# The third turn of a tile between the two halves of its value products, and its copy ahead of x

**Profiler page.** The page is one execution under the profiler, slowest core; times in us unless marked ns, Lnnn a source line. Parts: engine busy times, 40 slices in busy tenths (PEclk is TensorE's granted clock), DMA queues, the critical chain, the costliest instruction groups (busy, mean ns, idle before and its releaser), DMA issues.

```text
span 1054.5 us, 16773 instructions
## 1 busy us (share of the span) xinstructions
PE 1040.7 (99%) x6164; PEld 860.0 (82%) x6164; DVE 792.0 (75%) x1145; ACT 598.2 (57%) x985; POOL 197.4 (19%) x196
## 2 busy tenths in 40 slices
PE   7999999999999999999999999999999999999998
PEld 6878877888888888888888888888888888888887
DVE  4159888989989988998998998986663655736660
ACT  4357887877877977877787788822123111411111
POOL 4603332211212222221321312200012001200000
PEclk9999999999999999999999999999999999999999
DMA  9969986211211411321141140154552346323412
GB/s 295 262 162 224 239 212 229 64 41 40 85 45 45 151 53 55 91 88 62 52 134 45 45 175 1 70 202 179 208 207 83 140 150 246 153 100 140 148 62 80
DMA packets 132271, 133.52 MB, mean 127 GB/s; under 512 B 91517, under 2 KB 111997, under 8 KB 126845
## 3 DMA queue, kind: packets, MB, share of 16 engines
q1 hardware_dynamic: 130492, 129.72, 38.1%
q10 hardware_dynamic: 1728, 3.15, 0.9%
HBM read 98.24 MB, written 34.60 MB: 126 GB/s over the span
## 4 chain that ended last, share of the span: by engine, by line
PE 96%; DMA 2%; ACT 1%; DVE 1%; issue 0%; SPq 0%; ACTq 0%; DVEq 0%
PE banks L263 25%; PE banks L1633 25%; PE banks L1693 21%; PE banks L1729 6%; PE banks L1711 6%; PE banks L772 4%; PE banks L791 2%; PE banks L841 2%; PE banks L828 2%; PE banks L819 1%; DMA ring<-second_mlp_products_dram 1%; PE banks L761 1%; DMA w_raw<-in_moe_w 1%; PE banks L805 0%; ACT probs L559 0%
## 5 line engine op out<-in xcount | busy, mean ns | idle before, releaser
L263 PE MATMUL banks<-x_hi,weights 128*128 128x512 f32 x768 | 251.6, 390 | 0.0
L1633 PE MATMUL banks<-g_hi,weights 128*128 128x512 f32 x768 | 251.1, 389 | 0.0
L1693 PE MATMUL banks<-weights,ring 128*128 128x512 f32 x1008 | 232.4, 389 | 0.3 <-DMA ring<-second_mlp_products_dram 0.3
L1693 PEld LDWEIGHTS banks<-weights,ring 128*128 128x128 f32 x1008 | 189.1, 188 | 40.0 <-DMA ring<-second_mlp_products_dram 0.7
L263 PEld LDWEIGHTS banks<-x_hi,weights 128*128 128x128 f32 x768 | 144.2, 188 | 30.0
L1633 PEld LDWEIGHTS banks<-g_hi,weights 128*128 128x128 f32 x768 | 144.1, 188 | 30.0
L263 PE MATMUL banks<-x_lo,weights 128*128 128x512 f32 x384 | 149.4, 389 | 0.0
L1633 PE MATMUL banks<-g_lo,weights 128*128 128x512 f32 x384 | 149.4, 389 | 0.0
L1556 DVE TENSOR_TENSOR a<-a,banks 128x512 f32<-128x512 f32 x84 | 57.8, 688 | 64.2 <-PE banks L1693 63.4
L1556 DVE TENSOR_TENSOR b<-b,banks 128x512 f32<-128x512 f32 x84 | 57.5, 685 | 61.4 <-PE banks L1693 61.4
L1475 DVE SCALAR_TENSOR_TENSOR sq<-sq,bcoef,habs 128x512 f32<-128x512 f32 x96 | 78.1, 813 | 32.5 <-ACT sq L1283 31.9
(11 more groups left out here) (124 smaller groups left out, 1576.2 us busy)
## 6 DMA issues: line engine op xcount, KB each, us to landing
ring<-second_mlp_products_dram SPq DMA_DIRECT2D x24, 1792.0 KB, 7.3
v_sb<-in_v SPq DMA_DIRECT2D x44, 160.0 KB
qk_sb<-in_q SPq DMA_DIRECT2D x24, 256.0 KB, 3.7
x_transposed_dram<-y_sb SPq DMA_DIRECT2D x6, 1024.0 KB, 7.3
x_raw<-x_transposed_dram SPq DMA_DIRECT2D x5, 1024.0 KB, 6.4
w_raw<-in_moe_w SPq DMA_DIRECT2D x8, 512.0 KB, 4.6
raw_w<-in_moe_w_in SPq DMA_DIRECT2D x16, 256.0 KB, 3.4
raw_w<-in_moe_w_out SPq DMA_DIRECT2D x16, 256.0 KB, 3.6
```

The source lines that it names most:

```text
L263: last = nc.tensor.matmul(to[:, :], slot[:, m, a, cols], x[:, c, :], start=c == 0 and n == 0, stop=c == KC - 1 and n == 2)
L1633: last = nc.tensor.matmul(bank[4 + c][:, :], slot[:, m, a, cols], g[:, m % G_BUFS, :], start=m == 0 and n == 0, stop=m == SLOTS - 1 and n ...
L1693: last = nc.tensor.matmul(to[:, :], w[:, c, a, RING_OF[n], :], x[:, c, :], start=c == 0 and i == 0, stop=c == 1 and i == 2)
```

**Old kernel.**

| what | before |
|---|---|
| median of three runs | 1057.38 us |
| the profiled execution, its span | 1056.32 us, 1054.5 us |
| PE busy, share of the span | 1040.7 us, 99% |
| DVE busy | 792.0 us, 75% |
| ACT busy | 598.2 us, 57% |
| granted PE clock | full in all 40 slices of the span |
| chain that ended last: PE | 96% |
| one copy of turned queries, of turned keys (ACT) | 0.49 us, 0.61 us |
| tiles that turn (18 of 24) | from 71.96 us to about 150.8 us |

**Reference program.**

```python
# q, k, v: (4, 8, 768, 64); 8 memory keys; chunks of 32 queries, 16 keys to the left, 8 to the right
scores = scale * np.matmul(q_c, k_full.transpose(0, 1, 3, 2))
scores = scores - np.max(scores, axis=-1, keepdims=True)
a = np.exp(scores)
a = a / (np.sum(a, axis=-1, keepdims=True) + 1e-09)
out[:, :, c_start:c_end] = np.matmul(a, v_full)
...
x = attn_out, 3072 tokens x 512
h = x @ w_in                       # 512 -> 2048
g = P(h) / Q(h)                    # a cubic over a quadratic in |h|
x = g @ w_out                      # 2048 -> 512
out = ((x @ w1) * (x @ w2)) @ w3 @ w_out2
```

**Change tried.** The third turn of a tile is put between the products of the two windows of values. On ScalarE its copy is put ahead of the copy of x.

```diff
@@ scalar engine, tile_step
             if not last or pos < TPB - 2:
                 exp(*after(b, pos, 2))
+            if not last:
+                for c in TURNS[pos % 3][2:3]:
+                    copy_turned(b + 1, pos // 3, c)
             if keep:
                 keep_xT(b, pos)
             else:
                 copy_xT(b, pos)
-            if not last:
-                for c in TURNS[pos % 3][2:3]:
-                    copy_turned(b + 1, pos // 3, c)
             if not keep:
                 store_x(b, pos)
@@ tensor engine
-        def pv(b, pos):
+        def pv(b, pos, w):
 
             t, u = TPB * b + pos, pos % V_BUFS
-            pe.wait_ge(v_loaded[u], v_count(b, pos))
-            pe.wait_ge(xt_ready, t + 1)
-            pe.wait_ge(pT_ready, 2 * t + 2)
-            for w in range(2):
-                for h in range(H):
-                    e, at = D * (h % 2), h // 2 * P + w * WIN
-                    last = nc.tensor.matmul(bank[6][e:e + D, at:at + WIN], v_sb[0:KEYS, u, w, h * D:(h + 1) * D],
-                                            pT[0:KEYS, h, w * WIN:(w + 1) * WIN], start=True, stop=True)
-            last.then_inc(pv_done, 1)
+            if w == 0:
+                pe.wait_ge(v_loaded[u], v_count(b, pos))
+                pe.wait_ge(xt_ready, t + 1)
+                pe.wait_ge(pT_ready, 2 * t + 2)
+            for h in range(H):
+                e, at = D * (h % 2), h // 2 * P + w * WIN
+                last = nc.tensor.matmul(bank[6][e:e + D, at:at + WIN], v_sb[0:KEYS, u, w, h * D:(h + 1) * D],
+                                        pT[0:KEYS, h, w * WIN:(w + 1) * WIN], start=True, stop=True)
+            if w == 1:
+                last.then_inc(pv_done, 1)
...
-            pv(b, pos)
+            pv(b, pos, 0)
             for n in turns[2:3]:
                 turn(*n)
+            pv(b, pos, 1)
```

**Forecast.** The tensor engine was taken to bound the kernel between about 72 and 150 us. Terms of -0.6, +2.0, +1.2 and +1.4 us summed to +4.0, taken as +3.1: 1060.5 us, 8 times in 10 between 1057.3 and 1063.5.

**Outcome.** Run time stayed within half a per cent, up by 0.35%.

The changed kernel took 1060.23 us in the median (five runs, 1059.3 to 1060.72), the kernel before 1057.11 us (five runs, 1055.4 to 1057.43). The ratio is 1.0035 with a 95% interval of 1.0025 to 1.0046, so the change costs 2.6 to 4.9 us (1057.11 x 0.0025 and x 0.0046).

A forecast was written before the change was run, and what follows sets the result against it.

The forecast's parts named there:

- PE bounds these tiles, so what it loses there moves the end: Between about 72 and 150 us: the tensor engine is 99% busy and later stages have no slack to absorb its losses.
- 0.9 us off its sum: Whole kernel: +4.0 us taken as +3.1 us, for partly overlapping waits and the last batch's softmax wait possibly swallowing some.
- The third turn waits for the copy of the second: Twelve tiles with a third turn: it writes the second's bank; about 0.22 us in six, 0.11 us in six, +2.0 us.
- Changing between turns and values: Twelve tiles: a turn takes 0.51 us to the next start before values, 0.41 us before transposes; +1.2 us.
- x is copied later, and in the tiles behind a store the second turn waits for it: Last six turning tiles: ScalarE's store (0.34 us) precedes the probabilities' copy; four tiles lose another 0.35 us, +1.4 us.
- The next first turn no longer waits: Next tile's first turn: its wait for the third turn's copy, behind x's, goes; 0.12 us in about five tiles, -0.6 us.
- The rival that ScalarE's order is the cost: Turning tiles: cost from ScalarE copying x later; PE's order alone nearly free, 1057 to 1058 us; no chance given.

**Why the prediction was right, and where its sum was not.**

**The main cause.** The change costs 2.6 to 4.9 us (ratio 1.0035, interval 1.0025 to 1.0046), mainly because it cuts the value products of twelve tiles in two on the tensor engine (PE), which has no gaps to spare; it puts the tile's third turn, the transpose of a piece of the next batch's queries or keys, between them. A run of value products costs about 0.15 us once besides 0.03 us for each product (32, 24, 16 and 8 of them took 1.08, 0.85, 0.62 and 0.38 us to the next start), and a turn followed by values costs 0.09 us more than one followed by transposes (0.48 against 0.39 us with queries, 0.50 against 0.41 us with keys). That is 0.24 us in a tile with queries. In one with keys it is 0.28 us, since the transposes behind the values take 0.03 us more as well (0.91 against 0.88 us). In twelve tiles this makes 3.1 us of the 4.7 us that the 18 turning tiles lost in the trace (78.86 to 83.58 us). It was shown in two ways: with the third turn behind three quarters of the values, where nothing waits for a copy, tiles with queries and with keys still took 4.62 and 4.66 us where the kernel before took 4.38; and with one more break in the same work they took 4.95 and 5.11 us instead of the 4.65 and 4.81 us of the changed kernel.

The Trainium skill, page "TensorEngine Tiling (Array Packing)", section "Key Properties", says that changing the tiling mode, not just the tile, drains the engine. The trace agrees in that the value products (shape 96*64) and the turns (128*128 or 96*128) pay at each border, while a turn followed by the transposes of probabilities (128*96) goes on after 0.39 or 0.41 us. The page names no price; here it is 0.15 us per run. Which tiling mode each of them runs in stands in no view, and that the drain is the mechanism behind this price no run here shows.

**Point by point.**

- *PE bounds these tiles, so what it loses there moves the end.* Right. Of the 4.72 us lost by the nineteenth tile nothing came back: tiles 19 to 23 took 24.42 us before and 24.40 us after. The prediction had taken 0.9 us off its sum, in part because a wait for the softmax in the last batch might swallow some. That step failed: the wait is 1.50 us before and 1.51 us after; what PE waits for there came later by as much as PE did.
- *The third turn waits for the copy of the second: 0.11 us with queries, 0.22 us with keys, 2.0 us in all.* The mechanism was right, the size too large: 0.03 and 0.15 us, 1.1 us in all. The step that failed was to take half of the values as half of 1.08 us. Half a run takes 0.62 us to the next start, so the turn comes later by itself.
- *Changing between turns and values: 0.1 us, twelve times, 1.2 us.* Too small; this is the term of the main cause, 3.1 us. The prediction saw the turn's side of it (0.51 against 0.41 us to the next start) and missed that the values pay too, because before the change no tile cuts them.
- *x is copied later, and in the tiles behind a store the second turn waits for it: 1.4 us.* Right: 1.3 us more in tiles 14 to 18 than the terms above explain (2.17 - 0.89 us). With the store issued behind the copy of the next first turn, these five tiles took 23.05 instead of 24.85 us, the 13 others did not change (58.73 and 58.76 us), and the kernel took 1058.63 instead of 1060.23 us. The 1.8 us include waits that the kernel before had as well.
- *The next first turn no longer waits: -0.6 us.* Right as far as it can be read: of the four two-turn tiles without a store three fell from 4.18 to 4.05 us, and one had taken 4.04 us before. In the two behind a store it cannot be told apart from the late x; if they gained as much, five times 0.12 us is 0.6 us.
- *The total.* Forecast were +3.1 us, from a sum of 4.0; the medians show +3.1 us and the traces +4.7 us in the tiles. That the number came out so well is luck in good part. Errors of opposite sign met: the wait was put 0.9 us too high, the breaks 1.9 us too low, and the 0.9 us taken off the sum did not come back. The start of the first tile, which scattered between 70.00 and 71.96 us in seven profiles, is worth as much as any of these terms. And the medians show less than the tiles lost also because 13 of 22 executions of the kernel before had a granted clock that had fallen a little (0.998 in the mean) and took 1.4 us longer than the others, while none of the five of the changed kernel had; against the nine others of the kernel before it took 4.4 us more. Whether the new order keeps the clock up or these five were lucky stays open.

**The rival that ScalarE's order is the cost** fell. With PE's new order alone and ScalarE's old one, the 18 tiles took 86.57 us and the kernel 1064.92 us, against 83.58 and 1060.23 us with both. With ScalarE's new order alone the kernel took 1060.24 us, but by another way: the first 13 tiles lost less (57.82 us, against 58.73 us with both and 56.18 us before), the five behind a store lost more (26.02 us, against 24.85 and 22.68 us), up to 1.34 us of waiting at one turn, because x waited for a turn that came last. So each order needs the other, and both together are still slower than neither.

**Checking the sum.** Breaks 3.1, waits 1.1, late x 1.3, saved waits -0.6: 4.9 us; less 0.15 us for one tile of the kernel before that had been longer by itself (4.53 instead of 4.38 us), 4.7 us, as the trace has it. The late x is what was left over in tiles 14 to 18, and the waits are the difference of two kernels' tiles, so that the sum closes is in part by construction. The breaks are not: read from start to start inside a tile they come to the same 0.24 and 0.28 us.

**What to carry to other kernels.**

Before you move an operation into the middle of a run of matmuls of another shape, read what a run costs once: compare the time to the next start of runs of different lengths, and do not divide a run's time by its pieces. On an engine without gaps a break is paid in full, while the wait that it was to remove may have been, as here, 0.12 us in a few tiles. And look at what the moved copy pushes back on the other engine: a DMA issue of 0.34 to 0.39 us on ScalarE's queue ahead of a copy that PE needs soon turned a harmless delay into a wait.

**What the runs showed that was not expected.**

The kernel with the third turn at three quarters spent 0.8 us less than the changed one in the 18 tiles and was not faster in all. In its profile the granted clock fell in the last batch. The view of busy time by stretches, PE, of that kernel (columns: stretch, length, busy, granted clock, DMA share, GB/s):

```profile
161.07:162.57 1.50, 0.00 (x0) 0.98 0.78 221
162.57:166.19 3.62, 3.62 (x44) 0.54 0.62 171
```

and of the changed kernel in the same part of the work:

```profile
160.66:162.16 1.50, 0.00 (x1) 1.00 0.61 205
162.16:164.27 2.11, 2.11 (x44) 1.00 0.98 271
```

The second stretch of each follows an idle time of 1.51 us, a wait for the softmax. In one kernel the clock stayed at 2.4 GHz, in the other it was near its lower level, 1.2 GHz, and the same 44 matmuls took 3.62 instead of 2.11 us: 1.5 us for the whole kernel. Three of its five executions had a mean granted clock of 0.998, as the profiled one; the two at 1.000 took 1060.15 and 1060.9 us. So the clock explains part of its 1061.45 us, but that it is faster than the changed kernel at a full clock these two do not show.

The fall is not rare: it fits the 13 of 22 executions of the kernel before that had 0.998 and took 1.4 us longer, though where in them the clock fell no trace shows. All five executions of the changed kernel had 1.000, and so had all ten with the store issued later, which at 1058.63 us lie 2.8 us above the nine of the kernel before at a full clock, close to the 3.0 us of their tiles.

The kernel with ScalarE's order alone shows a fall in another place: after a wait of 1.34 us ahead of a second turn the clock averaged 0.53 from 154.4 to 157.4 us, and tile 19 took 4.74 instead of 3.58 us. There it cost nothing in the end: the tile behind took 3.63 instead of 5.00 us, for the wait for the softmax was gone, and tiles 19 to 23 together took 24.19 us against 24.42 us before. A wait on a busy engine can thus cost more than its length, if no later wait takes the loss up. Why the clock fell after the 1.51 us in one profile and not after the same idle time in the others stays open.
